# Grouping the up and down products of a sigmoid MLP by two and three, and an earlier first input

## The diff under test

The down products of a pair stand in two groups, 0 to 2 behind up product 1 and 3 to 5 behind up product 3. Up products 4, 5 and 6 are followed by 0 and 1 of the next pair. Two leftovers of the first MLP move with them (its last two down products, behind up products 1 and 4 of the first pair, and the copies behind them), the load of the down weights waits for one more product, and the first input's load is issued at the end of the last batch's first half and not early in its second half.

```diff
@@ sync of the first MLP
-            if last and h == 1:
+            if last and h == 0:
                 seven.all_stored(sp, B)
                 sp.wait_ge(s.y_stored, 48)
                 xin.load(sp, 0)
+            if last and h == 1:
                 sp.wait_ge(gate_done, F * i + 9)
                 first_weights(sp)
@@ sync of the second MLP
                     W.load_up(sp, (pair + 1) % M)
+                if not (first and pair == 0):
+                    sp.wait_ge(prod, 7 * n + 1)
                 W.load_down(sp, pair)
@@ scalar
-                if first and pair == 0:
-                    left.copy_act(act)
-                else:
+                if not (first and pair == 0):
                     hi(n - 1, pair - 1, C12)
...
                 sigmoid(n, C21, 4)
+                if first and pair == 0:
+                    left.copy_act(act)
@@ vector
                 mix(n, pair, 1, c[:, C11, :], u1, ALU.add, 0)
-                if none:
-                    left.copy_dve(dve)
...
                 mix(n, pair, 4, c[:, C21, :], u3, ALU.subtract, 3)
+                if none:
+                    left.copy_dve(dve)
@@ tensor
+        TILES_AT = {1: (0, 1, 2), 3: (3, 4, 5)}
+        LEFT_AT = {1: 0, 4: 1}
...
                     if first and pair == 0:
-                        if j < 2:
-                            left.down(pe, j)
-                    elif j < TT:
+                        if j in LEFT_AT:
+                            left.down(pe, LEFT_AT[j])
+                        continue
+                    for t in TILES_AT.get(j, ()):
                         if pair == 0:
-                            down(i - 1, n - 1, M - 1, j, False)
+                            down(i - 1, n - 1, M - 1, t, False)
                         else:
-                            down(i, n - 1, pair - 1, j, first)
+                            down(i, n - 1, pair - 1, t, first)
```

## The program it belongs to

```python
def _moe_ref(x, w_gate, w_val, w_out, rms_g):      # x: 4608 x 512, d_ff 1536
    rms = np.sqrt(np.mean(x * x, axis=-1, keepdims=True) + 1e-06)
    xn = x / rms * rms_g
    g = xn @ w_gate
    silu = g * (1.0 / (1.0 + np.exp(-g)))
    return (silu * (xn @ w_val) @ w_out).astype(np.float32)

def _moe2_ref(x, w_in, w_out):                     # d_ff 2048
    h = x @ w_in
    g = h * (1.0 / (1.0 + np.exp(-1.702 * h)))
    return (g @ w_out).astype(np.float32)
```

## The kernel as it stood

| what | us |
|---|---|
| time, median of three (lowest to highest) | 1582.96 (1582.38 to 1584.03) |
| the profiled execution: its time, its span | 1583.38, 1581.6 |
| TensorE busy in the span | 1541.1 (97%) |
| L1540, down matmuls of the second MLP: busy, idle before | 447.0, 1.5 |
| L1518, up matmuls of the second MLP: busy, idle before | 398.2, 0.4 |
| VectorE copy of an output tile, L1455 | 0.68 |
| twelve matmuls of 288 columns in the first MLP's steady steps | 1.74 |
| last six down products, idle before them | 0.78 |

### Its profile

One profiled execution on the slowest core, in us unless ns is written; L12 is line 12 of the kernel. 1 busy time (PEld: TensorE's weight loads), 2 busy tenths in 40 slices (PEclk: granted clock), 3 DMA queues, 4 the chain that ended last, 5 costly groups with the idle time before them and its releaser, 6 DMA issues.

```text
span 1581.6 us, 29153 instructions
## 1 busy us (share of the span) xinstructions
PE 1541.1 (97%) x10808; PEld 1356.2 (86%) x10808; DVE 769.7 (49%) x1418; ACT 640.8 (41%) x1362; POOL 600.0 (38%) x629
## 2 busy tenths in 40 slices
PE   6879999999999999999999999999999999999998
PEld 4548889898989898898898888888888888888887
DVE  4874544445454545455445445444534544544333
ACT  4765544444454544444433333323333333323222
POOL 1336434434343434344454333433432433432222
PEclk9989999999999999999999999999999999999999
DMA  9972212112121112112336456537456546554642
GB/s 382 403 299 70 93 53 83 66 62 84 49 82 52 70 43 89 59 69 108 115 135 246 161 213 233 219 148 298 153 214 232 215 156 260 192 204 168 239 176 110
DMA packets 63083, 249.24 MB, mean 158 GB/s; under 512 B 5393, under 2 KB 22801, under 8 KB 46865
## 3 DMA queue, kind: packets, MB, share of 16 engines
q1 hardware_dynamic: 62992, 248.01, 41.5%
HBM read 200.28 MB, written 47.71 MB: 157 GB/s over the span
## 4 chain that ended last, share of the span: by engine, by line
PE 91%; DVE 4%; ACT 2%; DMA 1%; issue 1%; POOL 1%; SPq 0%; DVEq 0%; ACTq 0%
PE ps L1540 25%; PE ps L1518 22%; PE ps L1162 19%; PE ps L1175 18%; PE ps L220 3%; PE ps L129 1%; DVE max L686 1%; PE ps L845 1%; PE ps L834 0%; DMA x_raw<-yT 0%; PE ps L801 0%; DVE sum L724 0%; DVE a L716 0%; PE ps L154 0%; DVE max L713 0%
## 5 line engine op out<-in xcount | busy, mean ns | idle before, releaser
L1540 PE MATMUL ps<-w_down,h_part 128*128 128x512 f32 x1728 | 447.0, 394 | 1.5 <-POOL h_part L1360 1.5
L1518 PE MATMUL ps<-x,w_up 128*128 128x384 f32 x2016 | 398.2, 336 | 0.4 <-issue 0.2
L1360 POOL TENSOR_TENSOR h_part<-c,h_part 128x384 fp32r<-128x384 f32 x192 | 197.8, 1041 | 487.9 <-ACT h_part L1389 487.9
L1518 PEld LDWEIGHTS ps<-x,w_up 128*128 128x128 f32 x2016 | 359.2, 188 | 26.1 <-issue 1.0
L1540 PEld LDWEIGHTS ps<-w_down,h_part 128*128 128x128 f32 x1728 | 317.4, 188 | 56.1 <-POOL h_part L1360 2.1
L1162 PEld LDWEIGHTS ps<-h_part,w_rest 128*128 128x128 f32 x2304 | 314.4, 188 | 54.8 <-issue 50.0
L1162 PE MATMUL ps<-h_part,w_rest 128*128 128x288 f32 x2304 | 347.5, 300 | 1.5 <-DVE y_out L1118 1.4
L1175 PE MATMUL ps<-a_part,m_part 128*128 128x288 f32 x2304 | 338.4, 296 | 10.4 <-DVE hid L1126 7.5
L1175 PEld LDWEIGHTS ps<-a_part,m_part 128*128 128x128 f32 x2304 | 315.8, 189 | 14.8 <-DVE hid L1126 9.1
L1045 POOL TENSOR_TENSOR h_part<-hid,h_part 128x288 fp32r<-128x288 f32 x192 | 159.2, 829 | 362.2 <-ACT h_part L1083 362.2
L1126 DVE TENSOR_TENSOR hid<-hid,ps 128x288 f32<-128x288 f32 x192 | 86.3, 449 | 282.9 <-ACT hid L1081 282.8
(11 more groups left out here) (93 smaller groups left out, 963.3 us busy)
## 6 DMA issues: line engine op xcount, KB each, us to landing
w_up<-w2d SPq DMA_DIRECT2D x48, 1792.0 KB, 7.3
w_down<-w2d SPq DMA_DIRECT2D x48, 1024.0 KB, 9.4
w2d<-ring SPq DMA_DIRECT2D x56, 256.0 KB, 2.0
k<-kT SPq DMA_DIRECT2D x8, 1152.0 KB, 10.7
q<-qT SPq DMA_DIRECT2D x8, 1152.0 KB, 11.0
yT<-y_out SPq DMA_DIRECT2D x16, 576.0 KB, 3.0
x_raw<-yT SPq DMA_DIRECT2D x6, 1536.0 KB, 12.2
v<-v SPq DMA_DIRECT2D x8, 1024.0 KB, 11.5
```

The source lines that it names most:

```text
L1360: nc.gpsimd.tensor_tensor(part[:, 1, :], c[:, k, :], part[:, 0, :].bitcast(F32), ALU.subtract).then_inc(h_lo, 1)
L1518: last = nc.tensor.matmul(bank(pair, j), W.tile(pair, j, w, k), xin.x[turn][:, j, x, k, :], start=(k == 0 and q == 0), stop=(k == 1 and q ...
L1540: last = nc.tensor.matmul(ps[:, t, :], h_part[:, pair % 2, k, h, at:at + P], W.down[:, pair % 2, f, w * BANK:w * BANK + BANK], start=(pair ...
```

## On the chip

Run time went up by 0.75%.

The changed kernel takes 1594.69 us (median of four runs, 1593.41 to 1596.50) against 1583.35: a ratio of 1.0075, 95% interval 1.0062 to 1.0087. The profiled execution took 1593.59 us for a span of 1591.7, which is 10.1 us more span than before.

The account below looks back on a forecast made before the run. TensorE was taken to bound the second MLP, so what counts is whether the new order makes it wait. 15.6 + 2.5 + 1.4 - 3 - 6.6 = about +10 us on 1583: 1593 us, range 1586 to 1598.

Parts of the forecast that it names:

- a wait that recurs in each pair: Second MLP: product 0 waits for VectorE's second read of product 5, 0.34 us late in 46 further pairs: +15.6 us.
- an earlier load: First MLP: first input's load can start some 5 us sooner, removing TensorE's idling and slow groups: about 6.6 us gained.
- The other side: Steady pairs: VectorE reads product 5 sooner than in the first, product 0 does not wait; near 1575 us, chance of faster 0.13.
- the bank alone: Pair boundary: product 0 reuses product 5's bank, so it needs both VectorE reads of it; 0.34 us late.
- The output copies: Five of the further pairs: a VectorE copy of 0.68 us also precedes the read product 1 needs: about +2.5 us.
- The tail: End of the kernel: down product 5 no longer covers the last split: +1.4 us.
- what comes back: Second MLP: fewer changes between up and down products and the first pair's saved waits give back about 3 us.
- equal matmuls keep one pitch in long and short runs: TensorE, second MLP: same pitch whatever the run length, so little to gain from fewer changes between up and down products.

## Looking back

### Why the prediction was right

The change slowed the kernel from 1583.35 to 1594.69 us because it took down product 5 from between up product 5 and what depends on it. The forecast was 1593 us, from 1586 to 1598, by a wait that recurs in each pair, less what an earlier load gives. With the load alone moved the kernel took 1577.57 us, so the regrouping by itself cost 17.1 us.

**The main cause.** Up product 0 of the next pair needs product 5's bank read twice by VectorE, and down product 0 needs what VectorE, ScalarE and GpSimd make of product 5. From the end of product 5's turn on TensorE (1304.58 in one ordinary pair of the changed kernel) the second read ends 1.2 us later, at 1305.80, and the low part 3.3 us later, at 1307.91. The old order gave TensorE one down product (1.39 us) and one up product (1.04 us) ahead of product 0, 2.43 us, and a second up product ahead of down product 0, 3.47 us in all: both waits were covered. The new order gives 1.04 and 3.12 us, and both come short by some 0.2 us. That this is the loss is shown by a run: with down product 5 put back behind up product 6, and all the rest of the change kept, an ordinary pair took 15.61 us instead of 15.95, and the kernel 1573.71 us.

**The size of the wait.** I took 0.34 us a pair from the first pair of the kernel before, where five up products already ran in a row and product 0 started that much late, and 15.6 us in all. Measured, it is 15.95 - 15.61 = 0.34 us, 15.3 us over 45 pairs. That the two figures are the same is in part luck. In the ordinary pairs product 0 starts only 0.26 us late in the mean (1.30 us behind product 6 instead of 1.04); another 0.11 us comes from product 0 itself, which takes 1.15 us from start to start behind the wait instead of 1.04, and 0.03 us goes off because down product 5 takes 1.36 us in the new order and 1.39 where it stands alone. The other side, that VectorE might read product 5 sooner in steady pairs, did not happen: it began its second read 0.7 us behind the product's turn in both.

**The name of the wait was too narrow.** I put it down to the bank alone. With one of the two reads made without the bank (that sum then leaves product 5 out), so that product 0 started on time, the kernel took 1596.13 us and the pairs were as long as ever: product 1 and down product 0 waited instead. With VectorE's substitute for that read also cut from 0.55 to 0.17 us, in the same order of products, it took 1578.12 us. In the first of these two runs product 1 was about 0.15 us late and down product 0 about 0.3 us late, without any wait at product 0. Several waits hang on product 5, and freeing one of them alone gave nothing. On the bank itself the Trainium skill, PSUM — Partial Sum Buffer, "PSUM bank collisions raise a hardware error", says that a matmul into a bank that another engine is reading must be kept off by a semaphore; the trace shows that guard at work, with product 0's weights going in 0.05 us behind the end of the second read. What an unguarded matmul would do no run here shows.

**The output copies.** I added 2.5 us for five pairs in which a VectorE copy of 0.68 us stands ahead of the read of product 6. Those pairs took 16.45 us instead of 15.95: 2.5 us. The mechanism held; the forecast did not say why 0.5 and not 0.68 us of each copy would count. In the timeline of the changed kernel product 1 (six up matmuls) waits for that read:

```profile
1338.05 0.69 DVE L1460 COPY o_low<-ps 128x512 f32<-128x512 f32 x1
...
1338.65 0.54 DVE L1447 TENSOR_TENSOR c<-u,ps 128x384 f32<-128x384 f32 x1
...
1339.24 1.33 PE L1526 MATMUL ps<-x,w_up 128*128 128x384 f32 x6 [0.21 <-DVE c L1447]
```

**The tail and what comes back.** I expected the wait before the last down products to grow by 1.4 us; it grew from 0.78 to 2.17:

```profile
1580.07 8.46 PE L1548 MATMUL ps<-w_down,h_part 128*128 128x512 f32 x36 [2.17 <-POOL h_part L1365]
```

I set about 3 us for fewer changes and the first pair's saved wait, without a working for it. That was too little, about 4.9 us came back: fewer changes are worth 0.085 us a pair, 3.8 us in all, and most of the rest is the first pair, whose wait of 0.73 us is gone. The forecast held that equal matmuls keep one pitch in long and short runs; a down product right behind an up product takes 1.39 us, the third of a run 1.36.

**The earlier load.** I expected 6.6 us: the waiting of 3.88 us and two slow groups of twelve matmuls behind it, which took 3.25 and 2.86 us instead of 1.74 (together 6.5). The second MLP's first product started 6.3 us sooner, and with the load alone moved the kernel took 1577.57 us, 5.8 less than before. The slow groups had a cause that the windows of the kernel before show (window, its length, busy time of PE, PEld, DVE, ACT and POOL with counts, granted clock, DMA share, GB/s):

```profile
781.00:786.00 5.00, 5.00 (x40) 5.00 (x40) 1.68 (x4) 1.22 (x4) 1.45 (x2) 1.00 0.65 200
787.60:791.40 3.80, 0.00 (x0) 0.00 (x0) 1.41 (x2) 1.14 (x2) 0.73 (x1) 0.83 0.40 160
791.50:794.40 2.90, 2.90 (x12) 2.90 (x13) 2.06 (x3) 2.20 (x4) 2.90 (x3) 0.50 0.03 6
```

TensorE did nothing from 787.6 to 791.4, and behind that its granted clock was 0.50, the level of 1.2 GHz. The page's forty slices of 40 us hide so short a stretch (and its third slice, earlier in the kernel, stands at eight tenths, not nine). Without the idle stretch the clock stays at 1.00, as the windows of the changed kernel show:

```profile
781.00:786.00 5.00, 5.00 (x40) 5.00 (x40) 2.66 (x6) 2.65 (x7) 2.53 (x3) 1.00 0.63 241
786.00:791.00 5.00, 5.00 (x40) 5.00 (x40) 2.76 (x5) 3.08 (x6) 4.63 (x4) 1.00 0.01 3
```

**What was missed.** The interval across the turn of the block loop grew from 16.17 to 18.33 us, 2.2 us that the sum did not have. It made up for the 1.9 us that came back beyond the 3 us expected; that the two misses cancel is luck.

Together, in us: 15.3 + 2.5 + 2.2 - 3.8 in the 46 intervals from pair to pair, 0.3 for the first pair and the tail together, and -6.3 for the load make the 10.1 by which the spans differ (the terms are rounded).

### What to carry to other kernels

When work is regrouped on the engine that sets the time, count for every result how much of that engine's own work stands between making it and the next use of its buffer or of what is derived from it, and hold that against the chain on the other engines; a stretch at the start or the end of the program that already runs in the new order shows the price. If several dependences on one result come due together, freeing one of them gains nothing until the next is shortened too. Here putting one product at another place was worth 21.0 us: 1573.71 us instead of 1594.69.

### What the runs showed of the hardware that was not expected

The turn of the block loop costs TensorE what the work already issued does not cover of the branch back to the loop's start. The branch on TensorE's sequencer (PEldq; count, shortest/median/longest in ns, start of the first and of the last) and the product 0 that follows the turn, in the kernel before, the changed kernel, and the one with down product 5 behind up product 6:

```profile
L1317 PEldq COMPARE_BRANCH  x2: 83/1709/3335, 1188.7 to 1440.2; - x2
...
1192.43 1.31 PE L1518 MATMUL ps<-x,w_up 128*128 128x384 f32 x6 [0.21 <-issue]
```

```profile
L1319 PEldq COMPARE_BRANCH  x2: 83/1709/3335, 1190.0 to 1448.3; - x2
...
1193.82 2.35 PE L1526 MATMUL ps<-x,w_up 128*128 128x384 f32 x12 [2.48 <-issue]
```

```profile
L1319 PEldq COMPARE_BRANCH  x2: 83/1708/3333, 1180.3 to 1431.3; - x2
...
1183.99 2.35 PE L1526 MATMUL ps<-x,w_up 128*128 128x384 f32 x12 [1.06 <-issue]
```

The loop's body runs twice, so its branch is taken once, at the first of the two starts, and left once. The taken branch lasts 3.33 to 3.34 us in these three kernels, the other 0.08. Meanwhile TensorE runs the matmuls already issued, which end 3.52, 1.33 and 2.67 us behind the branch's start (1192.22, 1191.34 and 1182.93); product 0 starts 0.4 to 0.5 us behind the branch's end. The idle time in between is 0.21, 2.48 and 1.06 us: with a down product of 1.39 us put last in the body, 1.42 us of the 2.48 went. The branch is not of one length: with the load alone moved it lasted 3.62 us, and in the two kernels that read product 5 once 3.92 and 3.66.

In each of the six traces one packet of 16 KB of the queue that carries instructions starts 1.0 to 1.6 us behind the taken branch's start and lands 1.4 us before its end. In the changed kernel, from 1190.0 to 1193.4 (queue: packets, MB, share of 16 engines):

```profile
q8 instruction: 1, 0.02, 1.7%
```

That the branch waits for this packet is read from these times; no record ties the two. The Trainium skill, Runtime: NRT & Kernel Launch, "Instruction fetch mechanics", states that a taken branch to a target outside the prefetched window makes the engine wait for a fetch. The traces agree with it, by the packet and by 3.34 us for the taken branch against 0.08 for the other.
